# High and low parts of the tokens side by side in one product, with halves of h and y, in a routed expert FFN on one core

## The diff under test

High and low parts of the tokens (and of h) lie side by side in `x_both` and `h_both`, so that one product of 448 columns takes the high weights with both, and a second of 224 columns adds the low weights with the high tokens to the right side. Each output block then has a PSUM bank of its own, so h is computed in two halves of four blocks and y in two halves of three. ScalarE copies the right side of each closed bank to SBUF, VectorE adds the left side, and rounding and splitting read the sum from SBUF. The second half starts in the banks of the first once they are added, and a unit of weights is freed in the second half. Steps of routing work are placed anew, and fewer units are prepared ahead at two steps of each expert pair. The filler count before the first threshold is 69 instead of 76. The first expert is computed as before.

```diff
     BUSY_TOKENS = [[6, 7], [0, 4]]
-    BUSY_SEARCH, BUSY_FLAGS, BUSY_PLACES, BUSY_VALUES = 76, 11, 14, 10
+    BUSY_SEARCH, BUSY_FLAGS, BUSY_PLACES, BUSY_VALUES = 69, 11, 14, 10
...
-        x_high = [sb(f"x_high{i}", [128, DC, CAP], F32R) for i in range(2)]
-        x_low = [sb(f"x_low{i}", [128, DC, CAP], F32R) for i in range(2)]
+
+        x_both = [sb(f"x_both{i}", [128, DC, 2, CAP], F32R) for i in range(2)]
         whole_h = ExitStack()
         h_full = sb("h_full", [128, EC, CAP], F32, whole_h)
         whole_h.close()
-        h_high = sb("h_high", [128, EC, CAP], F32R)
-        h_low = sb("h_low", [128, EC, CAP], F32R)
+
+        summed_h = ExitStack()
+        h_sums = sb("h_sums", [128, EC, 2, CAP], F32, summed_h)
+        summed_h.close()
+        h_both = sb("h_both", [128, EC, 2, CAP], F32R)
 
         ended = ExitStack()
         out_dT = sb("out_dT", [128, DC, PAIR], F32, ended)
         ended.close()
         y_high = sb("y_high", [128, DC, PAIR], F32R)
+        summed_y = ExitStack()
+        y_sums = sb("y_sums", [128, DC, PAIR], F32, summed_y)
+        summed_y.close()
         y_low = sb("y_low", [128, DC, PAIR], F32R)
...
-            return {OWN - 2: OWN + 2, OWN - 1: OWN + 4}.get(s, 0) if s < OWN else s + LEAD + 1
+
+            if s < OWN:
+                return {OWN - 2: OWN + 2, OWN - 1: OWN + 4}.get(s, 0)
+            return s - s % STEPS + OWN + DC - 2 if s % STEPS in (OWN - 2, OWN - 1) else s + LEAD + 1
 
...
+        H_READ, Y_READ = (2, DC), (DC + 2, OWN)
...
+        def step_of(half, c, n):
+            return (c + n * half) // 2 if (c + n * half) % 2 == 0 else None
...
-                    passes, later = (21, 22, 23, 24, 28, 30, 31, 32), (34, 35, 37, 41)
+                    passes, later = (21, 22, 24, 28, 30, 31, 32, 33), (34, 35, 37, range(41, 47))
                 elif r == 3:
-                    passes, later = (43, 45, 47, 48, 50, 51, 52, 53), (55, 57, 59, STEPS + 5)
+                    passes, later = (43, 45, 47, 48, 50, 51, 52, 53), (55, 57, 59, [STEPS + i for i in (3, 5, 8, 10, 12, 13)])
                 elif r % 2 == 0:
-                    passes, later = (9, 11, 13, 16, 22, 24, 26, 28), (31, 32, 34, 38)
+                    passes, later = (13, 22, 24, 28, 30, 31, 32, 33), (34, 35, 37, range(41, 47))
                 else:
-                    passes, later = range(42, 50), (51, 52, 54, STEPS + 3)
+                    passes, later = range(42, 50), (50, 51, 53, (56, 57, 58, 59, STEPS + 3, STEPS + 5))
                 PASS_AT[r] = [at + i for i in passes]
                 THR_AT[r], FLAGS_AT[r], IDX_AT[r] = [at + i for i in later[0:3]]
-                SEL_AT[r] = [at + later[3] + i for i in range(PIECES)]
+                SEL_AT[r] = [at + i for i in later[3]]
 
...
-                            w_high, w_low = part(unit, u, m)
-                            for i, (w, x) in enumerate(((w_high, x_high), (w_high, x_low), (w_low, x_high))):
-                                last = pe.matmul(to, w, x[r % 2][:, c, :], start=(opens and i == 0),
-                                                 stop=(closes and i == 2), skip_group_check=True)
...
+            def three_terms(bank, w_high, w_low, both, first, final):
+
+                def high():
+                    return pe.matmul(psum[:, bank, 0:2 * CAP], w_high, both.rearrange("p a s -> p (a s)"),
+                                     start=first, stop=final, skip_group_check=True)
+
+                def low():
+                    return pe.matmul(psum[:, bank, CAP:2 * CAP], w_low, both[:, 0, :], start=False, stop=False,
+                                     skip_group_check=True)
+
+                if final:
+                    low()
+                    return high()
+                high()
+                return low()
+
+            def hidden(r):
+                M = EC // 2
+                for half in range(2):
+                    for c in range(DC):
+                        u = w1_unit(r, c)
+                        step = step_of(half, c, DC)
+                        if step is not None:
+                            rows_back(w1_unit(r, step))
+                            routing(w1_unit(r, step))
+                        if half == 0:
+                            if c == 0:
+                                if r == 1:
+                                    pe.wait_ge(first_split, DC // 2)
+                                else:
+                                    pe.wait_ge(sel_split, PIECES * (r - 1))
+                                if r % 2 == 0:
+                                    pe.wait_ge(in_taken, FC * (r // 2))
+                                    pe.wait_ge(out_taken, DC * (r // 2 - 1) + M - 1)
+                            pe.wait_ge(w_split, splits(u + 1))
+                        for i in range(M):
+                            m = M * half + i
+                            if half == 1 and c == 0:
+
+                                pe.wait_ge(h_added, h_sum(r, i))
+                            last = three_terms(H_BANK + i, *part(unit, u, m), x_both[r % 2][:, c], c == 0, c == DC - 1)
+                            if c == DC - 1 and m < EC - 1:
+                                last.then_inc(h_done, 1)
+                        if half == 1:
+                            last.then_inc(unit_used, 1)
+
+            def returned(r):
+                M = DC // 2
+                for half in range(2):
+                    for c in range(EC):
+                        u = w2_unit(r, c)
+                        step = step_of(half, c, EC)
+                        if step is not None:
+                            routing(w2_unit(r, step))
+                        if half == 0:
+                            if c == 0:
+                                if r == 1:
+                                    pe.wait_ge(y_split, y_ready(0, DC - 1))
+                                elif r % 2 == 1:
+                                    pe.wait_ge(y_added, y_sum(r - 1, DC - 1))
+                                else:
+                                    pe.wait_ge(rows_taken, ROWS * (r // 2))
+                            pe.wait_ge(h_split, EC // 2 * (r - 1) + c // 2 + 1)
+                            pe.wait_ge(w_split, splits(u + 1))
+                        for i in range(M):
+                            m = M * half + i
+                            if half == 1 and c == 0:
+                                pe.wait_ge(y_added, y_sum(r, i))
+                            last = three_terms(Y_BANK + i, *part(unit, u, m), h_both[:, c], c == 0, c == EC - 1)
+                            if c == EC - 1 and m < DC - 1:
+                                last.then_inc(y_done, 1)
+                        if half == 1:
+                            last.then_inc(unit_used, 1)
 
...
-                        pe.wait_ge(y_split, DC // 2 * (2 * q + 1) + c // 2 + 1)
+                        pe.wait_ge(y_split, y_ready(2 * q + 1, c))
...
+            def take_right_h(r, m):
+                if m < EC - 1:
+                    act.wait_ge(h_done, h_closed(r, m))
+                else:
+                    act.wait_ge(unit_used, w1_unit(r, DC - 1) + 1)
+                act.copy(h_sums[:, m, LOW, :], psum[:, H_BANK + m % (EC // 2), CAP:2 * CAP]).then_inc(h_right, 1)
+
+            def take_right_y(r, m):
+                own = slice(CAP * (r % 2), CAP * (r % 2) + CAP)
+                if m < DC - 1:
+                    act.wait_ge(y_done, y_closed(r, m))
+                else:
+                    act.wait_ge(unit_used, w2_unit(r, EC - 1) + 1)
+                act.copy(y_sums[:, m, own], psum[:, Y_BANK + m % (DC // 2), CAP:2 * CAP]).then_inc(y_right, 1)
+
+            def round_h(r, i):
+
+                act.wait_ge(h_added, h_sum(r, 2 * i + 1))
+                act.activation(h_both[:, 2 * i:2 * i + 2, HIGH, :], h_sums[:, 2 * i:2 * i + 2, LOW, :], ACT.Relu
+                               ).then_inc(h_rounded, 1)
+
...
+            def round_y(r, m):
+                own = slice(CAP * (r % 2), CAP * (r % 2) + CAP)
+                act.wait_ge(y_added, y_sum(r, m))
+                act.copy(y_high[:, m, own], y_sums[:, m, own]).then_inc(y_rounded, 1)
 
...
+                            if k == OWN * i + H_READ[half]:
+                                for m in range(EC // 2 * half, EC // 2 * half + EC // 2):
+                                    take_right_h(r, m)
+                            if k == OWN * i + Y_READ[half]:
+                                for m in range(DC // 2 * half, DC // 2 * half + DC // 2):
+                                    take_right_y(r, m)
+                        if k == OWN * i + Y_READ[1]:
+                            for m in range(DC // 2, DC):
+                                round_y(r, m)
...
+            def add_h(r, m):
+
+                dve.wait_ge(h_right, h_sum(r, m))
+                dve.tensor_tensor(h_sums[:, m, LOW, :], psum[:, H_BANK + m % (EC // 2), 0:CAP], h_sums[:, m, LOW, :],
```

(120 more changed lines are left out.)

51 lines of the change are left out of this document (33 added, 18 removed).

## The program it belongs to

```python
# attention: q, k, v (4, 12, 448, 64), float32
scores = matmul(q, k.T) / sqrt(64) - log(448)
x = matmul(1 / (1 + exp(-scores)), v)              # -> (1792, 768)
# routing: tokens go to 8 experts, best logit first, 224 tokens each
logits = x @ w_gate                                 # (1792, 8)
for e in range(8):                                  # w1 (8, 768, 1024), w2 (8, 1024, 768)
    h = maximum(x[mask_e] @ w1[e], 0)
    y[mask_e] = h @ w2[e]
# last FFN: w_in (768, 2048), w_out (2048, 768)
h = y @ w_in
g = maximum(h, 0) + alpha * minimum(h, 0)
out = g @ w_out
```

## Baseline

| | us |
|---|---|
| time, median of 3 runs | 1015.33 (1014.48 to 1017.47) |
| the profiled execution, its own time | 1018.44 |
| its span | 1016.8 |
| TensorE busy | 992.3 (98%) |
| VectorE busy | 562.4 (55%) |
| ScalarE busy | 397.0 (39%) |
| GpSimd busy | 180.8 (18%) |
| granted TensorE clock, mean | 0.999 |

### Its profile

The page is one execution under the profiler, slowest core; times in us unless marked ns, Lnnn a source line. Parts: engine busy times, 40 slices in busy tenths (PEclk is TensorE's granted clock), DMA queues, the critical chain, the costliest instruction groups (busy, mean ns, idle before and its releaser), DMA issues.

```text
span 1016.8 us, 16391 instructions
## 1 busy us (share of the span) xinstructions
PE 992.3 (98%) x6510; PEld 851.8 (84%) x6510; DVE 562.4 (55%) x1282; ACT 397.0 (39%) x642; POOL 180.8 (18%) x197
## 2 busy tenths in 40 slices
PE   7999999898999999999999999999999999999997
PEld 5555555467999999899999999999999999999996
DVE  4444343588678538948852873696358547221212
ACT  5767777511242223455222225531221455222212
POOL 0100000015420101244000024340101425000001
PEclk9999999999999999999999999999999999999999
DMA  9999985347598787676969646579785446976601
GB/s 212 273 277 270 253 259 175 139 154 255 143 322 320 230 190 250 230 185 204 368 235 242 238 146 174 176 267 341 229 241 181 142 129 197 372 244 216 217 1 55
DMA packets 122473, 222.48 MB, mean 219 GB/s; under 512 B 53056, under 2 KB 70752, under 8 KB 122064
## 3 DMA queue, kind: packets, MB, share of 16 engines
q1 hardware_dynamic: 89120, 121.14, 38.0%
q0 software_dynamic: 20304, 90.61, 28.1%
q10 hardware_dynamic: 12976, 9.70, 3.9%
HBM read 184.84 MB, written 36.58 MB: 218 GB/s over the span
## 4 chain that ended last, share of the span: by engine, by line
PE 93%; DVE 3%; ACT 2%; issue 1%; DMA 0%; POOLq 0%; POOL 0%; ACTq 0%; DVEq 0%
PE psum L1012 23%; PE psum L1026 22%; PE psum L959 11%; PE psum L989 10%; PE psum L740 7%; PE psum L724 7%; PE psum L708 2%; PE psum L954 2%; PE psum L984 2%; PE psum L841 1%; DVE hits L1606 1%; PE psum L906 1%; PE psum L766 1%; PE psum L894 1%; PE psum L758 1%
## 5 line engine op out<-in xcount | busy, mean ns | idle before, releaser
L1012 PE MATMUL psum<-y_high,unit 128*128 128x448 f32 x768 | 230.8, 369 | 0.5 <-DVE y_low L1520 0.4
L1026 PE MATMUL psum<-g_high,unit 128*128 128x448 f32 x756 | 228.0, 369 | 0.9 <-DVE g_low L1531 0.9
L1012 PEld LDWEIGHTS psum<-y_high,unit 128*128 128x128 f32 x768 | 144.3, 188 | 13.7 <-issue 1.2
L1026 PEld LDWEIGHTS psum<-g_high,unit 128*128 128x128 f32 x756 | 142.0, 188 | 14.2 <-DVE g_low L1531 1.9
L1012 PE MATMUL psum<-y_low,unit 128*128 128x448 f32 x384 | 140.7, 367 | 0.0
L1026 PE MATMUL psum<-g_low,unit 128*128 128x448 f32 x378 | 138.6, 367 | 0.0
L1210 ACT ACTIVATE above<-psum 128x448 f32<-128x448 f32 x64 | 34.9, 546 | 246.2 <-PE psum L1012 240.5
L1503 DVE TENSOR_TENSOR unit<-raw,unit 128x768 fp32r<-128x768 f32 (+1 forms) x106 | 109.6, 1059 | 38.7 <-ACT unit L1184 30.5
L1526 DVE SCALAR_TENSOR_TENSOR below<-below,neg_alpha,above 128x448 f32<-128x448 f32 x64 | 43.7, 683 | 148.9 <-ACT below L1211 148.7
L959 PE MATMUL psum<-x_high,unit 128*128 128x224 f32 x672 | 117.8, 276 | 1.0 <-issue 1.0
L989 PE MATMUL psum<-h_high,unit 128*128 128x224 f32 x672 | 115.7, 276 | 1.4 <-issue 1.4
(11 more groups left out here) (192 smaller groups left out, 1302.5 us busy)
## 6 DMA issues: line engine op xcount, KB each, us to landing
unit<-ffn_parts SPq DMA_DIRECT2D x120, 768.0 KB, 6.4
ffn_parts<-pre_parts POOLq DMA_DIRECT2D x24, 768.0 KB, 6.8
ffn_parts<-unit SPq DMA_DIRECT2D x8, 768.0 KB, 6.7
q_in<-in_q_dram SPq DMA_DIRECT2D x24, 224.0 KB, 4.7
v_in<-in_v_dram SPq DMA_DIRECT2D x24, 224.0 KB, 6.7
k_in<-in_k_dram SPq DMA_DIRECT2D x23, 224.0 KB, 6.2
pre_raw<-in_moe_w_in_dram ACTq DMA_DIRECT2D x12, 384.0 KB, 6.9
pre_raw<-in_moe_w_out_dram ACTq DMA_DIRECT2D x12, 384.0 KB, 6.3
```

The costliest lines, as they stand in the source:

```text
L1012: last = pe.matmul(psum[:, in_bank(m), 0:PAIR], w, y[:, c, :], start=(c == 0 and i == 0), stop=(c == DC - 1 and i == 2))
L1026: last = pe.matmul(psum[:, OUT_BANK + d, 0:PAIR], w, g[:, m % 2, :], start=(m == 0 and i == 0), stop=(m == (FC - 1 if q < GROUPS - 1 else ...
```

## Expected

TensorE was taken to bound the kernel where the change acts. Spacing -15, joins +10 and +1 more summed to about -4 us: 1011 us, range 1001 to 1021, with chances 0.52 faster, 0.24 the same, 0.24 slower.

## Timing with the edit

Run time went up by 2.1%.

The changed kernel takes 1037.61 us (median of 4 runs, 1036.34 to 1038.46) against 1015.62 us for the kernel before (1014.48 to 1017.47): a ratio of 1.0214, 95% interval 1.0194 to 1.0234. It is 22 us slower; the forecast was 1011 us, faster.

A forecast was written before the change was run, and what follows sets the result against it.

The forecast's parts named there:

- A triple costs 0.313 in place of 0.335 us, 15 us back: In the seven experts, one 448-column and one 224-column product replace three of 224 columns; 672 triples give about 15 us back.
- A join costs 0.7 us, 14 joins, 10 us: Mid h and mid y of each expert, TensorE waits for ScalarE copy and VectorE add: 0.7 us average, 10 us.
- the allowance for engines that are inside a cast or split: At the joins, waits of 0.4 (h) and 0.6 us (y) grow when an engine is busy about 1 us: 0.7 average.
- Weights freed in bursts, 0 to 3 us: In the experts, weights are held over both halves and freed in bursts, put at 0 to 3 us.
- VectorE gains some small work per expert but loses passes to w_in: In the experts, VectorE gains some 5 us of small work each but loses search passes to the w_in steps.
- The strongest way to the other side: joins of 1.5 us each, 21 us in all, and a time of 1021 us: ScalarE and VectorE reach the experts' joins late, behind casts and splits: 1.5 us each, 1021 us; slower overall given 0.24.

## Review

### Why the forecast was wrong

**Main cause of the measured outcome.** The 22 us come from where the change put the routing steps of the expert rounds in the FFN, a part that the forecast gave no price at all. (Round r is the routing work for expert r: search passes, a threshold, indices, turned tokens. It runs in the steps of the group before; a stretch is TensorE's time from its first product to that of the next stretch.) The two middle FFN stretches grew from 121.6 and 122.3 to 133.4 and 132.1 us, 21.6 us in all, though their own products are the same. With the new table of steps alone in the kernel before, the time rose from 1016.0 to 1036.9 us. With only the odd rounds from round 5 on moved again in the changed kernel (passes two steps later, threshold two steps behind the last pass, no tokens turned at steps 56 to 59), both stretches fell to 122.5 us and the ratio from 1.0214 to 1.0029.

**How the steps cost it.** Each engine works in its own order, and TensorE waits for a routing result at a fixed place. Three meetings went wrong in each of the two groups:

- The threshold of the odd round was placed one step behind its last pass. In VectorE's and TensorE's timelines of the changed kernel the pass began at 597.34, TensorE came to the threshold at about 598.6 and got it at 600.42.

```profile
597.34 2.07 DVE L1774 TENSOR_SCALAR_CACHE_REDUCE hits<-rank_in,trial 128x1792 bf16<-128x1792 f32 x1
...
600.13 0.23 DVE L1796 TENSOR_SCALAR thr_rows<-expert_row,bound 128x8 f32<-128x8 f32 x1
```

```profile
598.22 0.37 PE L1089 MATMUL psum<-y_high,unit 128*128 128x448 f32 x1
600.42 0.53 PE L902 MATMUL psum<-thr_rows,ones_f 128*128 128x8 f32 x2 [1.83 <-DVE thr_rows L1796]
```

- The tokens turned at step 59 stand, in ScalarE's order, ahead of the last rounding of g, and TensorE turns them only when it is about to need that g. ScalarE: tokens at 638.30, a weight cast, and only then `g_high` at 639.49; TensorE waited 2.50 us, in each group.

```profile
638.30 0.35 ACT L1257 CAST x_both<-psum 128x224 fp32r<-128x224 f32 x1 [1.76 <-PE psum L931]
638.54 1.05 ACT L1265 CAST unit<-raw 128x1024 fp32r<-128x1024 f32 x1
639.49 0.57 ACT L1320 CAST g_high<-below 128x448 fp32r<-128x448 f32 x1
```

- The odd round's first passes stand over the even round's token splits, and need a copy to `rank_in` (the scores that they search, 896 KB by DMA, 14.1 us here) that can go out only behind the even round's indices. These now stand five steps ahead of the first pass, where it had been eight. This cost 0.7 and 1.5 us; with the indices one step later still it cost 9.2 and 6.1 us.

**The idle time was paid twice.** Behind most of the waits of 1.8 to 4.2 us the granted clock was 0.50 for 3.4 or 6.8 us: from 467.4 to 474.2 us, for instance, around the wait of 4.2 us in y of expert 2. At that level (1.2 GHz) a pair of one wide and one narrow product starts every 0.59 us instead of 0.31:

```profile
468.20 0.61 PE L1001 MATMUL psum<-h_both,unit 128*128 128x448 f32 x1
...
468.79 0.60 PE L1001 MATMUL psum<-h_both,unit 128*128 128x448 f32 x1
...
469.38 0.60 PE L1001 MATMUL psum<-h_both,unit 128*128 128x448 f32 x1
```

The window 467.4 to 474.2 us thus holds 22 products where about 44 (6.8 us at two per 0.31 us) would fit. Behind the waits of 1.83, 2.12, 2.30 and one of 2.50 us it was the same for 3.4 us each, which costs half of it, 1.7 us; the second wait of 2.50 us had no fall behind it. In the second group waits of 6.5 us and two such falls make 9.9 of the 11.8 us by which the FFN grew, in the third waits of 7.0 us and one fall make 8.7 of 9.8; most of the rest is the turned tokens that moved in (about 1.3 us each). The Trainium skill (TensorE: Matmul & The Clock Gate, "What's actually happening") says that the array drops to 1.2 GHz when idle and returns to 2.4 GHz after sustained work. The trace agrees, with 0.59 us a pair at a granted clock of 0.50 and 0.31 us at 1.00. A forecast of a wait of 2 us or more in a kernel with TensorE at 98% should have this second price, as likely and not as certain: in the traces of the eight kernels of this case the clock fell at 24 of 30 such waits (1.8 us or longer, from expert 1 on) and not at six of 1.9 to 2.5 us.

**Point by point.**

- "A triple costs 0.313 in place of 0.335 us, 15 us back": right. The trace has 0.31 us, and with three narrow products put back in the changed kernel an undisturbed y stretch went from 15.5 to 16.5 us, 14 us over 14 stretches. The Trainium skill (TensorE: Matmul & The Clock Gate, "Back-to-back issue gap") gives the gap of an isolated matmul as columns / 2.4 + 2.5 ns, and says that in a stream this counts too little at few columns, where weight loads come in, and too much at many. By the formula alone, as an estimate from that page, one product less would save only 2.5 ns a triple, 1.7 us in all. The trace does not agree: 0.022 us a triple.
- "A join costs 0.7 us, 14 joins, 10 us" (the second half of h or y waits until copy and add have freed the banks of the first): near in the sum, wrong in how it is spread. Copy (347 ns) and add (388 ns) were as assumed, and a first bank was free 1.2 us after its last product started, where 1.3 was forecast. In undisturbed y stretches the product behind the join starts 0.61 us after the one ahead of it in place of 0.21, a cost of 0.4 us; in h it is 0.77 us in four experts, a cost of 0.56 us, and nothing in three. That is about 4 us for thirteen joins: the allowance for engines that are inside a cast or split was hardly needed. The fourteenth took another 4 us: y of expert 1 waited 2.30 us since the first pass of round 2 (step 21) stands in VectorE's order right ahead of the add (step 22), and half clock for 3.4 us followed.
- "Weights freed in bursts, 0 to 3 us": too small. It cost 6.3 us in the y stretch of expert 2 (17.0 to 23.3 us): a 4.24 us wait for one unit and 6.8 us at half clock. With units freed late in the kernel before and nothing else changed the same stretch took 26.9 us and the whole kernel 16 us more, about 4 of them ahead of expert 1, where that edit changes nothing. The late unit is one whose gather is issued right behind the 896 KB copy to `rank_in`: it took 13.4 us to land, 15.5 us with only the freeing changed, and 11.7 us (to its last packet) in the kernel before, where it was issued 7 us earlier in the expert and no unit was late.
- "VectorE gains some small work per expert but loses passes to w_in", with no term for it in the sum: the step that failed. The moved steps cost about 20 us. I read the move of passes as relief of the experts and never asked what the FFN would then wait for. Stretches that show almost no wait on a trace are not safe: before the change the FFN had its passes, thresholds and turns spaced so that each result lay ready, and the diff changed precisely that spacing.
- "The strongest way to the other side: joins of 1.5 us each, 21 us in all, and a time of 1021 us": neither the cause nor the size. All joins together took about 8 us, and the measured 1037.6 us lie 17 us above this and outside the forecast's range, too.

**What stays tied together.** The steps could not simply be put back: with the old steps from round 4 on, the changed kernel took 1034.6 us, because search passes then stand ahead of joins and of the next expert's weights (one wait of 7.3 us), while the FFN was healed (123.4 us). So, as far as these runs show, the passes had to leave the experts, and the fault is where the later steps of the odd rounds were put, not that passes moved. Even with that healed the changed kernel is at 1.0029 and not faster: the 11 us that wide products (15) and thirteen joins (4) leave are spent on the join in y of expert 1 (2.14 us of wait, then 3.4 us at half clock), on the late unit in y of expert 2 (4.76 us and 3.4 us at half clock), on a unit late for the h of experts 3 and 5 (1.2 us each), on turned tokens (0.74 us, twice) and on the threshold of each even round (0.84 us, three times, one step behind its last pass as well). Two parts of the change were not tried alone: the 69 filler products in place of 76, and the fewer units prepared ahead at two steps of each pair. Expert 1 begins at 280.9 us in the trace of the changed kernel and at 279.4 us before, within the 278.5 to 283.5 us of the eight kernels' traces.

### What to carry to other kernels

When a diff moves work between fixed places in several in-order engines, check each moved result against its reader: how long its chain takes, what stands ahead of it on every engine on the way, and when the reader arrives; do this in the stretches that look untouched, too. A small saving on a saturated engine (here 11 us in 1016) is lost to a handful of waits of 2 us, each of which can bring half a clock with it. Holding a ring of buffers over two passes turns evenly spaced transfers into late bursts; look then for the transfer that is slow already (here the gather behind a large copy), since the lead that hid it is gone.

### What the runs showed of the hardware

- Products of fp32r with 224 columns are spaced 0.112 us and with 448 columns 0.20 to 0.21 us, each with its own weight load: two narrow ones cost 0.022 us more than one wide one.
- In the changed kernel five waits of TensorE of 1.8 to 4.2 us came with 3.4 or 6.8 us at a granted clock of 0.50; one of 2.50 us did not. Over the traces of all eight kernels it was 24 of 30 waits of 1.8 us or longer.
- VectorE carried 83 us of work in a 122 us FFN stretch without one wait of TensorE above 0.84 us, and TensorE was busy for 120.7 us of it: VectorE at 68% in a well-ordered stream held nothing up.
- The copy of 896 KB to `rank_in` kept its 128 packets moving for 10.3 us in the kernel before, and a gather of weights issued 1 to 2 us behind it moved its last packet 11.7 us after its issue; with several gathers in a row behind the same copy that gather landed after 13.4 and 15.5 us.
